# Own program for block 0's attention, and a new order of the first loads and weight splits, in a three-stage float32 kernel on one Trainium2 core

## What was changed

Block 0's attention gets functions of its own. The host lays out q of block 0 (and of block 1's first pair) block-diagonally, so that no ScalarE copy (`spread_q`) puts it there; each of these q transfers is 384 KB where it was 192 KB. The four pairs have own places for q, k and v and own banks for scores; transposes, spread probabilities and outputs have two each. `start()` splits 4 weight pieces instead of 8, their low parts on VectorE rather than on GpSimd, and the remaining 28 are spread over step 1's turns, whose waits for 12, 20 and 28 pieces are unchanged; turn 0 waits piece by piece. The first transfers come in a new order, with block 1's k, q and v between the weights. Cut to its core:

```diff
-AT_START = 8
+AT_START = 4
...
+        q_side, k_side = HALF_W // 2, HALF_W + HALF_W // 2
+        wide = CHUNKS * KEYS
+        spread_bd = wg_rows[:, :, :].rearrange("p e n -> p (e n)")
+        first_q = [first_in[:, q_side + p * wide:q_side + (p + 1) * wide].rearrange("p (c s) -> p c s", c=CHUNKS)
+                   for p in range(PAIRS)]
+        first_k = [first_in[:, k_side + p * wide:k_side + (p + 1) * wide] for p in range(PAIRS)]
+        first_v = [spread_bd[:, p * wide:(p + 1) * wide] for p in range(PAIRS)]
+        first_prob = [first_in[:, at + PAIRS * wide + i * BLOCK:at + PAIRS * wide + (i + 1) * BLOCK]
+                      for at in (q_side, k_side) for i in range(2)]
+        other_bd = spread_bd[:, PAIRS * wide:(PAIRS + 1) * wide].rearrange("p (g t s) -> p g t s", g=CHUNKS, t=2)
+        first_scores = [s_bank, h_bank[0], y_bank[0], y_bank[1]]
+        first_pt, first_bd, first_o = [pt_bank, h_bank[1]], [prob_bd[:, :, :, :], other_bd], [o_bank, y_bank[2]]
...
-        def start_pieces(p):
-            return range(p * AT_START // PAIRS, (p + 1) * AT_START // PAIRS)
...
-        def doubled(it, p):
-            return isinstance(it, int) and it == 0 and p % 2 == 1
...
+            def load_first_qk(p):
+                eng.dma_start(first_q[p], q_first[p].rearrange("p (c s) -> p c s", c=CHUNKS)).then_inc(first_qk[p], 16)
+                eng.dma_start(first_k[p], k_ctx[0, p]).then_inc(first_qk[p], 16)
+            def load_first_v(p):
+                eng.dma_start(first_v[p], v_ctx[0, p]).then_inc(first_v_in[p], 16)
...
-            load_q(0, 0)
-            load_k(0, 0)
-            load_v(0, 0)
-            load_q(0, 1)
-            load_k(0, 1)
+            load_first_qk(0)
+            load_first_qk(1)
+            load_first_v(0)
+            load_first_qk(2)
+            load_first_v(1)
+            load_first_qk(3)
             load_first(0)
-            load_v(0, 1)
-            load_q(0, 2)
-            load_k(0, 2)
+            load_first_v(2)
+            load_first_v(3)
+            eng.dma_start(q_bd[:, :, :], q_first[PAIRS].rearrange("p (c s) -> p c s", c=CHUNKS)).then_inc(first_qk[PAIRS], 16)
+            load_k(1, 0)
             load_first(1)
-            load_q(0, 3)
-            load_k(0, 3)
-            load_v(0, 2)
-            load_q(1, 0)
-            load_k(1, 0)
-            load_v(0, 3)
+            load_k(1, 1)
+            load_q(1, 1)
+            load_v(1, 0)
             load_first(2)
             load_first(3)
...
-            for c in range(PAIRS, 2 * CHUNKS_W):
-                load_first(c)
-            load_ahead(1, 0)
+            load_k(1, 2)
+            load_q(1, 2)
+            load_first(4)
+            load_first(5)
+            load_v(1, 1)
+            load_k(1, 3)
+            load_q(1, 3)
+            load_first(6)
+            load_first(7)
             eng.wait_ge(pv_done, PAIRS)
             eng.dma_start(wg_rows[:, :, :], w_gate_t.partition_broadcast(P)).then_inc(rows_known, 16)
-            with eng.Fori(1, BLOCKS - 1) as blk:
+            load_v(1, 2)
+            load_ahead(1, PAIRS - 1)
+            load_ahead(2, 0)
...
-            eng.memset(q_bd[:, :, :], 0.0).then_inc(pool_step, 1)
             eng.memset(prob_bd[:, :, :, :], 0.0).then_inc(pool_step, 1)
+            eng.memset(other_bd, 0.0).then_inc(pool_step, 1)
...
-                for p in range(PAIRS):
-                    rest_of_first(start_pieces(p))
+                eng.wait_ge(lo_split, AT_START)
...
+            def first_exp(p):
+                eng.wait_ge(first_less, p + 1)
+                eng.activation(first_prob[p], first_prob[p], ACT.Exp, scale=SCALE).then_inc(exp_done, 1)
+            def first_move_pt(p):
+                eng.wait_ge(pt_done, p + 1)
+                if p == 0:
+                    eng.wait_ge(zero_stored, 16)
+                if p >= 2:
+                    eng.wait_ge(pv_done, p - 1)
+                for t in range(2):
+                    half = slice(t * KEYS, (t + 1) * KEYS)
+                    eng.activation(first_bd[p % 2][half, :, t, :],
+                                   first_pt[p % 2][half, 0:BLOCK].rearrange("p (g s) -> p g s", s=CHUNK), ACT.Copy)\
+                       .then_inc(pt_ready, 1)
+            def first_move_x(p):
+                eng.wait_ge(pv_done, p + 1)
+                eng.activation(x_hi[:, 0, p, :], first_o[p % 2][:, 0:BLOCK], ACT.Copy).then_inc(x_hi_done, 1)
...
             def start():
-                spread_q(0, 0)
-                spread_q(0, 1)
-                softmax_exp(0, 0)
-                spread_q(0, 2)
-                for p in range(PAIRS):
-                    move_pt(p)
-                    if p + 1 < PAIRS:
-                        softmax_exp(0, p + 1)
-                    if p == PAIRS - 1:
-                        spread_q(1, 0)
-                    round_first(start_pieces(p))
-                    if p + 3 < PAIRS:
-                        spread_q(0, p + 3)
-                    move_x(0, p, 0)
+                first_exp(0)
+                first_exp(1)
+                first_move_pt(0)
+                first_exp(2)
+                first_move_pt(1)
+                first_exp(3)
+                first_move_x(0)
+                round_first(range(0, 1))
+                first_move_pt(2)
+                first_move_x(1)
+                round_first(range(1, 2))
+                first_move_pt(3)
+                first_move_x(2)
+                round_first(range(2, AT_START))
+                first_move_x(3)
...
+            def first_softmax_in(p):
+                eng.wait_ge(scores_done, p + 1)
+                scores = first_scores[p][:, 0:BLOCK].rearrange("p (c k) -> p c k", k=KEYS)
+                link(first_step_done, eng.memset(scores[0:KEYS, 0, 0:LEFT], MASKED))
+                link(first_step_done, eng.tensor_reduce(first_max[:, p, :], scores, AX, ALU.max))
+                eng.tensor_tensor(first_prob[p].rearrange("p (c k) -> p c k", k=KEYS), scores,
+                                  first_max[:, p, :].unsqueeze(2).to_broadcast([P, 6, KEYS]), ALU.subtract)\
+                   .then_inc(first_less, 1)
+            def first_softmax_out(p):
+                total = first_sum[:, p, :]
+                probs = first_prob[p].rearrange("p (c k) -> p c k", k=KEYS)
+                eng.wait_ge(exp_done, p + 1)
+                link(first_step_done, eng.tensor_reduce(total, probs, AX, ALU.add))
+                link(first_step_done, eng.tensor_scalar(total, total, 1e-9, None, ALU.add))
+                link(first_step_done, eng.reciprocal(total, total))
+                eng.tensor_tensor(probs, probs, total.unsqueeze(2).to_broadcast([P, 6, KEYS]), ALU.mult)\
+                   .then_inc(first_soft, 1)
+            def first_rest_of_x(p):
+                eng.wait_ge(x_hi_done, p + 1)
+                eng.tensor_tensor(x_lo[:, 0, p, :], first_o[p % 2][:, 0:BLOCK], x_hi[:, 0, p, :].bitcast(F32), ALU.subtract)\
+                   .then_inc(x_split, 1)
             def start():
-                for p in range(PAIRS):
-                    softmax_in(0, p, 0)
-                    softmax_out(0, p)
-                    if p > 0:
-                        rest_of_x(0, p - 1, 0)
-                rest_of_x(0, PAIRS - 1, 0)
+                first_softmax_in(0)
+                first_softmax_in(1)
+                first_softmax_out(0)
+                first_softmax_in(2)
+                first_softmax_out(1)
+                first_softmax_in(3)
+                first_softmax_out(2)
+                first_rest_of_x(0)
+                first_softmax_out(3)
+                first_rest_of_x(1)
+                first_rest_of_x(2)
+                for w in range(AT_START):
+                    eng.wait_ge(hi_split, w + 1)
+                    rest_of_piece(piece(0, w))
+                first_rest_of_x(3)
...
+                if isinstance(it, int) and it == 1 and p == 0:
+                    eng.wait_ge(first_qk[PAIRS], 16)
...
+            def first_scores_of(p):
+                eng.wait_ge(first_qk[p], 32)
+                scores_into(first_scores[p], first_q[p], first_k[p])
+            def first_transpose_p(p):
+                eng.wait_ge(first_soft, p + 1)
+                if p >= 2:
+                    eng.wait_ge(pt_ready, p * 2 - 2)
+                transpose_into(first_pt[p % 2], first_prob[p])
+            def first_values(p):
+                eng.wait_ge(pt_ready, p * 2 + 2)
+                eng.wait_ge(first_v_in[p], 16)
+                if p >= 2:
+                    eng.wait_ge(x_split, p - 1)
+                values_into(first_o[p % 2], first_v[p], first_bd[p % 2])
...
+                        if isinstance(it, int) and it == 1:
+                            eng.wait_ge(lo_split, k + 1)
...
             def start():
-                scores(0, 0)
-                scores(0, 1)
-                for p in range(PAIRS):
-                    transpose_p(0, p)
-                    if p + 2 < PAIRS:
```

(147 more changed lines are left out.)

## What the kernel has to compute

```python
# attention: B=4, H=8, S=768, D=64; chunks of 32 queries, keys = 8 memory + 16 left + 32 own + 8 right = 64
q_c = q[:, :, c_start:c_end]
scores = scale * np.matmul(q_c, k_full.transpose(0, 1, 3, 2))
a = np.exp(scores - np.max(scores, axis=-1, keepdims=True))
a = a / (np.sum(a, axis=-1, keepdims=True) + 1e-09)
out[:, :, c_start:c_end] = np.matmul(a, v_full)
# x: 3072 tokens x 512
h = x @ w_in                                   # 512 x 2048
y = (h * (1.0 / (1.0 + np.exp(-h)))) @ w_out   # 2048 x 512
# routed layer: one of 8 experts for each token
logits = y @ w_gate + modality_bias[modality_id]
out[mask] = gate_w[mask, None] * (np.maximum(y[mask] @ w1[e], 0.0) @ w2[e])
```

## Baseline

| What | Value |
|---|---|
| Median of 3 runs | 997.91 us (995.35 to 999.04) |
| Span of the profiled execution | 998.9 us |
| TensorE busy, whole span | 948.2 us (95%) |
| VectorE, ScalarE, GpSimd busy, whole span | 471.6, 330.0, 272.1 us |
| Chain that ended last: PE, DMA | 90%, 3% |
| 0 to 36.7 us: TensorE busy, VectorE busy, granted clock | 15.87 us, 17.74 us, 0.78 |
| 0 to 36.7 us: rate of the transfers | 299 GB/s |
| 36.7 to 48.8 us: TensorE busy, rate of the transfers | 6.29 us, 412 GB/s |
| 48.8 to 60 us: TensorE busy, granted clock | 11.20 us, 0.90 |
| 60 to 125 us, three windows: TensorE busy, granted clock | 65.00 us, 1.00 |

### One profiled run, no edit

How to read it: one execution, slowest core, us unless ns; L and a number is a source line. 1 busy time by engine, 2 the same in 40 slices (tenths; PEclk the granted TensorE clock), 3 DMA queues, 4 the chain that set the end, 5 groups by cost and what they waited for, 6 DMA issues and landing times.

```text
span 998.9 us, 17777 instructions
## 1 busy us (share of the span) xinstructions
PE 948.2 (95%) x5896; PEld 815.5 (82%) x5897; DVE 471.6 (47%) x1117; ACT 330.0 (33%) x675; POOL 272.1 (27%) x285
## 2 busy tenths in 40 slices
PE   3599999999999999999999999999899999999993
PEld 3488888888888888888988888978788888888872
DVE  4333378368268258358448538645422422222221
ACT  4455343333343243343243323342322322222220
POOL 3267322222222222231232234230222222222211
PEclk9699999999999999999999999989999999999997
DMA  7921112342342142151241012232311111111101
GB/s 272 383 72 58 48 41 72 59 61 72 60 61 73 58 65 70 59 62 44 86 31 50 24 49 83 85 86 96 128 55 44 36 38 48 37 49 36 50 33 35
DMA packets 31426, 71.64 MB, mean 72 GB/s; under 512 B 5359, under 2 KB 9455, under 8 KB 31184
## 3 DMA queue, kind: packets, MB, share of 16 engines
q1 hardware_dynamic: 22208, 50.39, 19.3%
q0 software_dynamic: 5904, 13.57, 4.5%
q10 hardware_dynamic: 3200, 6.34, 1.9%
HBM read 57.53 MB, written 13.02 MB: 71 GB/s over the span
## 4 chain that ended last, share of the span: by engine, by line
PE 90%; DMA 3%; SPq 1%; issue 1%; ACT 1%; DVE 1%; POOL 0%; ACTq 0%; POOLq 0%; DVEq 0%
PE bank L1298 26%; PE bank L1284 26%; PE bank L1483 14%; PE bank L1355 13%; PE bank L1269 3%; PE bank L1245 2%; PE bank L1494 2%; DMA q_in<-q_t 2%; PE bank L1344 1%; PE bank L1255 1%; DMA token_lists<-token,slot 1%; SPq L374 0%; SPq L378 0%; PE bank L1320 0%; SPq L356 0%
## 5 line engine op out<-in xcount | busy, mean ns | idle before, releaser
L587 POOL TENSOR_TENSOR g_lo<-g_raw,g_hi 128x384 fp32r<-128x384 f32 x128 | 131.3, 1026 | 420.8 <-ACT g_hi L779 382.7
L742 ACT ACTIVATE g_raw<-bank 128x384 f32<-128x384 f32 x128 | 62.9, 491 | 361.5 <-PE bank L1284 351.0
L1284 PE MATMUL bank<-x_hi,w_hi 128*128 128x384 f32 x512 | 176.3, 344 | 0.0
L1284 PE MATMUL bank<-x_hi,w_lo 128*128 128x384 f32 x512 | 173.3, 338 | 0.0
L1284 PE MATMUL bank<-x_lo,w_hi 128*128 128x384 f32 x512 | 172.2, 336 | 0.0
L1298 PE MATMUL bank<-w_hi,g_hi 128*128 128x512 f32 x384 | 156.5, 408 | 2.2 <-POOL g_lo L587 2.2
L913 DVE SCALAR_TENSOR_TENSOR g_raw<-g_raw,bank 128x384 f32<-128x384 f32 x128 | 70.7, 552 | 186.2 <-ACT g_raw L742 184.5
L1298 PE MATMUL bank<-w_hi,g_lo 128*128 128x512 f32 x384 | 151.3, 394 | 0.0
L1298 PE MATMUL bank<-w_lo,g_hi 128*128 128x512 f32 x384 | 151.1, 393 | 0.0
L925 DVE CUSTOM_DVE_ANT_0 products<-y_sb,wg_rows 128x512 f32<-128x512 f32 x168 | 142.7, 849 | 4.5
L1284 PEld LDWEIGHTS bank<-x_hi,w_hi 128*128 128x128 f32 x512 | 96.6, 189 | 6.1
(11 more groups left out here) (169 smaller groups left out, 1191.5 us busy)
## 6 DMA issues: line engine op xcount, KB each, us to landing
k_in<-k_ctx SPq DMA_DIRECT2D x32, 384.0 KB, 4.6
v_in<-v_ctx SPq DMA_DIRECT2D x30, 384.0 KB, 3.2
w_raw<-w SPq DMA_DIRECT2D x8, 1024.0 KB, 5.5
token_rows<-y_sb ACTq DMA_DIRECT2D x8, 774.0 KB
q_in<-q_t SPq DMA_DIRECT2D x30, 192.0 KB, 3.6
w_raw<-w_in SPq DMA_DIRECT2D x4, 1024.0 KB, 9.1
w_raw<-w_out SPq DMA_DIRECT2D x4, 1024.0 KB, 10.3
wg_rows<-w_gate_t SPq DMA_DIRECT2D x1, 2048.0 KB, 15.2
```

The source lines that it names most:

```text
L587: eng.tensor_tensor(g_lo[:, f % 2, :], g_raw[:, f % 2, :], g_hi[:, f % 2, :].bitcast(F32), ALU.subtract).then_inc(g_split, 1)
L742: eng.activation(g_raw[:, f % 2, :], h_bank[f % 2][:, 0:BLOCK], ACT.Tanh, scale=0.5)\
L1284: mm = eng.matmul(h_bank[f % 2][:, 0:BLOCK], a, b, start=(k == 0 and n == 0), stop=(k == KC - 1 and n == 2))
```

## On the chip

Change in run time: -0.67%.

The kernel after took 990.62 us (989.41 to 990.83), the kernel before 998.47 us (995.35 to 1000.03): a ratio of 0.9933, with a 95% interval of 0.9917 to 0.9950, so faster by 0.5 to 0.8%. The profiled execution spans 989.1 us, that of before 998.9 us.

What follows compares the result with a forecast made beforehand. TensorE's chain was taken to set the end, with all gains before 49 us. Terms of -11, -7 and +6 us gave -12 us, to 986 us, with 979 to 992.5 us in 8 of 10 cases.

Steps and rivals of the forecast that it cites:

- First product 11 us earlier: Start of the feed-forward layer: its first product moves from 36.76 us to 25.5 us, 11 us earlier.
- The stall at turn 2, 7 us: After turns 0 and 1: q of pair 1 lands near 24 us, removing a 6 us stall and about 1 us at half clock.
- New stalls of 6 us: Waits for GpSimd's pieces: about 4 us at turn 4, 2 us at turn 12, under 0.5 us at turn 8.
- that slower end: First product held at 33 us, turn 1 waiting for q's copy, stalls of 12 us with falling clock: about 1003 us.

## Afterwards

### Why the prediction was right in direction and too large in size

The forecast was 986 us, 12 us faster than before, with 979 to 992.5 us as its range; measured were 990.6 us, 7.9 us faster by the medians and inside the range. It had three terms: -11 us for an earlier first product of the feed-forward layer, -7 us for the old stall ahead of turn 2, +6 us for new stalls at the turns 4, 8 and 12. The third was mis-sized: the new stalls cost about 13 us. That the error looks smaller in the time is in part luck. The two gains came out 1.3 us larger than forecast together, and of the 7.9 us 1.9 us lie outside the three terms, behind the place where they can be added up.

**The main cause of the measured time.** The gain that is left comes from the new order of the loads. With the new order alone, on the kernel before, the time was 990.0 us, as good as the whole change; with the old order put back into the changed kernel it was 1007.1 us. The new attention program does bring the feed-forward layer forward by 11.6 us, and the thinner start, with 4 pieces of weights split instead of 8, costs that again: with the same 28 pieces distributed one turn earlier over step 1, the changed kernel took 978.5 us, 12.2 us less. What the attention program is worth depends on the order of the loads. With the old order it gains little: the kernel before with 4 pieces in the start took 1008.7 us, the changed kernel with the old order 1007.1 us, 1.6 us less (4.3 us at turn 13 in their traces), and both have the same distribution of pieces. With the new order and the pieces in time it gains 11.6 us (990.0 against 978.5 us; 10.6 us at turn 13).

**First product 11 us earlier: right.** It started at 25.12 us instead of 36.76 us, where 25.5 us was forecast. It was summed pair by pair from durations in the trace (scores 1.55 us, VectorE passes of 0.56 us, the copies), and they came back: scores from 5.14 us (5 us forecast), the last values done at 24.05 us (24 us). The transfers set part of this pace: TensorE waited 1.3, 1.6 and 0.6 us for them ahead of the scores of pairs 1 to 3. VectorE's softmax was no longer held up by GpSimd. A VectorE product of 0.56 us took 1.35 us where GpSimd subtracted pieces in the kernel before; in the changed start GpSimd subtracts nothing and it takes 0.56 to 0.57 us for all four pairs. The Trainium skill, "SBUF — State Buffer", section "SBUF: two separate sides", says that the two engines lock a shared pair of ports against each other, also for a VectorE operation with two inputs in that memory beside a GpSimd operation that reads it; the durations here agree. With 4 pieces in the start as the only change the first product came 2.1 us earlier; how the other 9.5 us divide over the missing copies of q, the own buffers and the new order of the pairs, no run takes apart.

**The stall at turn 2, 7 us: right.** TensorE had waited 5.8 us for block 1's second q and then run slowly; taken at turn 13, the new load order alone gives 7.7 us. What held q was its place in the queue: in the kernel before it was issued at 34.94 us and landed 11.2 us later, behind four 1 MB weights. With the new order alone it was issued at 33.93 us, the weights behind it, and its copy at 40.05 us waited for nothing. So the gain lies in what stands ahead of q, not in an earlier issue. The Trainium skill, "DMA: Bandwidth & Descriptors", section "Queues, rings and completion order", says that each transfer engine takes its descriptors in ring order; the trace agrees. The order must be right for all pairs: with the loads of pair 1 alone moved up, the next pair's q took 15.3 us to land and the kernel stayed at 997.9 us.

**New stalls of 6 us: this is the term that was mis-sized; they cost 13.3 us.** The forecast saw the mechanism: turns 4, 8 and 12 wait for 12, 20 and 28 pieces, and the last of them is now ordered in the turn just ahead, behind that turn's tanh, rounding and low part. It missed on two counts. First, it priced turn 8 at under 0.5 us. The piece that turn 8 waits for is now the first of turn 7; in the old trace turn 6 held 1 piece, in the new distribution it holds 3, so GpSimd comes to that piece later (it starts at 68.7 us), and the wait was 2.25 us. The idle times were 3.8, 2.25 and 1.96 us, 8.0 us in all, where 6 to 6.5 us were forecast. Second, it charged only idle time. The granted clock fell to 0.50 behind the first wait and was 0.68 in the 3.2 us behind the second; turn 4's first product took 4.21 us instead of 2.10 us, turn 8's 3.24 us instead of 2.30 us, and the second products behind them 2.91 and 2.46 us instead of 2.09 us: with smaller ones, about 4.8 us. The last 0.5 us is turn 0, which waits in places for its own low parts. The run with the pieces a turn earlier, which had turn 0's waits too, was 12.3 us ahead at turn 13, near the 12.8 us of the three waits. A falling clock stood in the forecast only as the way in which the kernel might end slower, though it had itself counted about 1 us at half the clock behind the old 6 us stall. Its time for that slower end, 1003 us, does not follow from what it names: a first product at 33 us and 12 us of stalls give about 1006 us, unless part of the old stall is gained too.

**The sum** closes at the start of turn 13's first product: -11.6 - 7.7 + 13.3 = -6.0 us, which is 97.66 against 103.69 us in the two traces. In the profiled executions the kernel after gains 0.8 us more up to the last store of token rows, and about 3 us in the expert layer, whose code the change leaves as it was.

That the new waits come from the distribution, and neither from GpSimd's load nor from the earlier start, two runs show: the kernel before with nothing changed but 4 pieces in the start had the same three waits of 8.0 us and took 1008.7 us; the changed kernel with the pieces one turn earlier had none of them. That the slow products come from the clock is shown by their durations when extra matmuls fill the waits (2.38 and 2.21 us); what that is worth in the whole kernel's time was not settled, since 1.1 us is within the spread, and a later wait of 1.96 us then lost the clock instead.

### What to carry to other kernels

When work is taken out of a prologue and spread over a loop, go through every wait that counts it, and place the last counted unit a full turn ahead: here one table of numbers was worth 12.2 us, as much as the whole rewritten prologue (11.6 us with the new order). A shorter prologue is worth its gain only if what the next stage needs first lies early in the transfer queue: this one gained 1.6 us with the old order of the loads; move the loads of all its pairs together, since moving those of one handed the wait on. Price an idle gap of TensorE at its length plus the slow products behind it: here 8.0 us of idling cost about 12.8 us.

### What the hardware showed that I had not expected

The clock's answer to an idle gap was not the same for gaps of the same length. With 1.96 us of idling ahead of turn 12, the granted clock stayed at 1.00 in the changed kernel and the product took 2.36 us; with extra matmuls filling the waits ahead of turns 4 and 8, the same 1.96 us was followed by a granted clock of 0.57 for 4 us and a product of 3.91 us. The windows from the idle gap on, first the changed kernel, then the one with filled waits (start and end in us, length, busy time of TensorE, of its weight load, VectorE, ScalarE and GpSimd, then the granted clock):

```profile
90.00:92.20 2.20, 0.24 (x2) 0.01 (x1) 0.00 (x0) 1.33 (x3) 2.20 (x3) 1.00 0.00 0
92.20:94.60 2.40, 2.40 (x16) 2.15 (x18) 0.00 (x0) 0.01 (x1) 1.17 (x1) 1.00 0.00 0
```

```profile
86.00:88.30 2.30, 0.40 (x2) 0.00 (x0) 0.00 (x0) 1.50 (x3) 2.22 (x3) 1.00 0.00 0
88.30:92.30 4.00, 3.94 (x14) 3.69 (x16) 0.00 (x0) 0.00 (x0) 1.24 (x2) 0.57 0.00 0
```

Without a gap ahead of it this product takes 2.11 us, so the price of the same short gap varied between 0.25 and 1.8 us. The gap of 3.8 us ahead of turn 4 lost the clock in the changed kernel: 0.50 in the 4.3 us behind it. What makes the difference between the two short gaps stays open; in the changed kernel, and in the two other runs that kept all three gaps and where the product took 2.35 us (4 pieces in the start of the kernel before, and the changed kernel with the old order), earlier gaps had been followed by low clocks; in the run that lost the clock TensorE had been kept busy at those places.
